# Two of the query side's feature products on GpSimd instead of VectorE, in a fused attention and two-expert-layer kernel

## The chip, the cores and the metric

The kernel runs on one core of a Trainium2 chip. The metric is the device time of one execution in microseconds (us). Three executions of the kernel before took 312.59 us in the median, 311.59 to 312.97.

## What is computed

Random-feature attention over 4 batches, 4 heads and 1088 positions, then a capacity-limited mixture of 8 experts on the 4352 tokens, then a soft mixture with 32 slots. The change lies in the attention, of which this is the reference:

```
def phi(x):
    a = np.einsum('rd,bhsd->bhsr', S1, x)
    b = np.einsum('rd,bhsd->bhsr', S2, x)
    return np.einsum('bhsi,bhsj->bhsij', a, b).reshape(*x.shape[:-1], r * r)
q_p, k_p = (phi(q), phi(k))
kv = np.einsum('bhsf,bhsd->bhfd', k_p, v)
z = np.sum(k_p, axis=2)
num = np.einsum('bhsf,bhfd->bhsd', q_p, kv)
den = np.einsum('bhsf,bhf->bhs', q_p, z)[..., None] + 1e-06
return (num / den).astype(np.float32)
```

With r = 8, each token and head has two factors of 8 numbers, a and b, and its 64 features are all products of one with the other. The expert layers that follow assign every token to an expert by its rank, one expert after the other, gather its tokens, and multiply by its two weight matrices.

## The kernel before

It is one program written engine by engine. Each engine goes through its instructions in the order of the text and waits on counting semaphores, so the order of the work is the order in which the lines stand. The 4352 tokens are 34 tiles of 128, in five groups (KGROUPS) of 8, 8, 8, 8 and 2 tiles. abg numbers the factor groups: 0 to 4 are the key groups, 5 to 9 the query groups, and NG is 5. So the second query group is n = 6 and the fourth is n = 8.

Key side. TensorE forms the factors of a group (factors, L435), ScalarE copies them from PSUM to the tile ab (copy_ab, L827), VectorE multiplies them out into the tile feats (features, L982: one multiply of 128x2048 elements, with both operands in SBUF and each broadcast along one axis), and TensorE accumulates features against values (keys_values, L447). VectorE then copies the sums out (copy_kv, copy_turned, copy_shares).

Query side. The 34 tiles are taken as 17 pairs, u = 0 to 16. For a pair TensorE transposes the features (turn_q, L493), ScalarE copies them (L857), TensorE forms the numerators (numerators, L508), and VectorE does the per-pair steps (divide, L1075): a denominator (L1081), its reciprocal (L1082), the gate shares (L1083) and, in values (L1090), the attention output x (L1094). TensorE does turn_q(u) and then numerators(u-1), with factors of a later group every fourth pair. Numerators go through four PSUM banks, so numerators(u) waits until x of pair u-4 is written. ab and feats have two buffers each, taken in turn by n. VectorE's order for this side is features(6), divide(0) to divide(3), features(7), divide(4) to divide(7) with a sum over heads for the gate (gate_sums, L1053) ahead of the last, features(8), divide(8) to divide(11), features(9), divide(12) to divide(16) with the other two sums. These lines place features(7) to features(9):

```
for u in range(PAIRS):
    if u >= 1 and (2 * (u - 1)) % AB_GROUP == AB_GROUP - 2 and NG + 2 + (2 * u) // AB_GROUP - 1 < 2 * NG:
        features(NG + 1 + (2 * u) // AB_GROUP)
    divide(u)
```

After the last sum, VectorE and TensorE go through the ranking, and the expert phases follow.

GpSimd fills constants at the start, then waits for the last key sums (L370) and fills l2s, which takes over the memory of the values (L371, L372), waits for the last factors (L373) and fills ytok, which takes over the memory of the queries (L374 to L377). Its next work is the gather of the first expert's tokens (L388). The SyncE queue stores the cleared l2s to memory (L297) ahead of the stores of x (L301).

Of the kernel before, what the change touches and what calls it, by code (L numbers as in the profile page):

```python
# [5 lines left out]
ALU = mybir.AluOpType  # L6
# [9 lines left out]
P = 128  # L16
BATCH, HEADS, SEQ, HD = 4, 4, 1088, 32
R = 8
# [41 lines left out]
AB_GROUP = 8  # L60
KGROUPS = [list(range(g, min(g + AB_GROUP, TILES))) for g in range(0, TILES, AB_GROUP)]
# [19 lines left out]
def build(nc, qT, kT, v, w_blocks, wg, wts, phi, u, out):  # L81
    with ExitStack() as ctx:
        def sb(name, shape, dt):
            return ctx.enter_context(nc.sbuf_tensor(name, shape, dt))

        def sem(name):
            return ctx.enter_context(nc.semaphore(name))
# [17 lines left out]
        ab = sb("ab", [P, 2, AB_GROUP, HEADS, 2, R], F32)  # L105
        feats = sb("feats", [P, 2, AB_GROUP, HEADS * FEAT], F32)
# [94 lines left out]
        def parts(flat, total, *sizes):  # L201
            assert sum(sizes) <= total, sizes
            at_word, views = 0, []
            for words in sizes:
# [30 lines left out]

        names = ("loaded_w loaded_wg warm_ready sit_zeroed kvt_turned kvt_ready shares_ready shares_copied "
                 "share_ready h2t_zeroed h2t_ready h2t_copied so8_ready zeroed consts vone_ready ab_ready "
                 "ab_copied feats_ready kv_ready kvt_zeroed kvz_ready feats_used qt_ready qt_copied num_ready "
                 "x_ready x_stored dve_step mask_ready above_ready counts_ready flag_ready digit_ready "
                 "above_row_ready base_ready tie_ready tieranks_ready member_ready ranks_ready onehot_ready "  # L240
                 "idx_summed listed_ready idx_picked idx_ready turn_known gathered l2_scattered xt_ready xst_copied h_ready relu_done "
# [6 lines left out]
        S = {n: sem(n) for n in names}  # L248
# [4 lines left out]

        NG = len(KGROUPS)
        PAIRS = TILES // 2
        x_rows = x_dram.rearrange("(c p) d -> p c d", p=P)
        l2_rows = l2_dram.rearrange("(p c) d -> p c d", p=P)
        out_rows = out.rearrange("(p c) d -> p c d", p=P)
        abg = [(w, g) for w in range(2) for g in range(NG)]
# [5 lines left out]
        BY_VECTOR = [n for n in range(len(OUT_BANKS)) if n not in BY_SCALAR]  # L265
        REUSED = {n: [m for m, (w1, q1, _) in enumerate(OUT_BANKS[:n]) if (w1 % 2, q1) == (w % 2, q)]
                  for n, (w, q, _) in enumerate(OUT_BANKS)}

        block = ctx.enter_context(nc.Block())

# [66 lines left out]
        def _(pool):  # L337
# [29 lines left out]
            pool.iota(rankw_i[:], pattern=[[-1, EXPERTS]], base=EXPERTS, channel_multiplier=0)\  # L367
                .then_inc(S["grid_ready"], 1)

            pool.wait_ge(S["kv_ready"], BATCH)  # L370
            pool.memset(l2s, -BIG).then_inc(S["l2s_zeroed"], 1)  # L371
            pool.memset(l2t[:, TILES:4 * PER_QUAD], 0.0).then_inc(S["l2t_padded"], 1)  # L372
            pool.wait_ge(S["ab_ready"], 2 * NG)  # L373
            pool.memset(ytok[:, :, D:YW], 1.0).then_inc(S["l2s_zeroed"], 1)  # L374
            for n, (a, z) in enumerate(((TAIL, 2 * TAIL), (2 * TAIL, P))):
# [46 lines left out]
        def _(pe):  # L422
# [70 lines left out]
            def turn_q(u):  # L493

                g, j = (2 * u) // AB_GROUP, (2 * u) % AB_GROUP
                if j == 0:
                    pe.wait_ge(S["feats_ready"], NG + g + 1)
                if u == 0:
                    pe.wait_ge(S["kvt_ready"], BATCH - 1)
                if u >= 2:  # L500
                    pe.wait_ge(S["qt_copied"], u - 1)
                for k in range(2):
                    for hp in range(2):
                        mm = pe.transpose(psum[:, 2 + u % 2, (2 * k + hp) * P:(2 * k + hp + 1) * P],
                                          feats[:, (NG + g) % 2, j + k, hp * P:(hp + 1) * P], ident[:])
                mm.then_inc(S["qt_ready"], 1)
# [15 lines left out]

            for u in range(PAIRS + 1):
                if u < PAIRS:
                    if (2 * u) % AB_GROUP == 0 and NG + 2 + (2 * u) // AB_GROUP < 2 * NG:
# [280 lines left out]
            for n in range(0, len(OUT_BANKS), 2):  # L806
# [7 lines left out]
                for step_no in range(most):  # L814
                    for w, q, tiles in pair:
                        i = step_no - (most - len(tiles))
# [9 lines left out]
        def _(act):  # L826
            def copy_ab(n):  # L827
                which, g = abg[n]
                k = len(KGROUPS[g])
                act.wait_ge(S["ab_ready"], n + 1)  # L830
                if n >= 2:
                    act.wait_ge(S["feats_ready"], n - 1)
                act.copy(ab[:, n % 2, 0:k].rearrange("p t h j r -> p (t h j r)"),  # L833
                         psum[:, n % 2, 0:k * 64]).then_inc(S["ab_copied"], 1)

            def copy_v(g):
                tiles = KGROUPS[g]
                act.wait_ge(loaded_v[g], 16)
                act.copy(vone[:, tiles[0]:tiles[-1] + 1, :, 0:HD],
                         v_sb[:, tiles[0]:tiles[-1] + 1].rearrange("p t (h d) -> p t h d", h=HEADS))\  # L840
                    .then_inc(S["vone_ready"], 1)
# [5 lines left out]
            for n in range(NG + 2):  # L847
                copy_ab(n)
                if n < NG:
                    copy_v(n)  # L850
            for u in range(PAIRS):
                if (2 * u) % AB_GROUP == 0 and NG + 2 + (2 * u) // AB_GROUP < 2 * NG:
# [118 lines left out]
        def _(dve):  # L971
# [8 lines left out]
                dve.wait_ge(S["dve_step"], count[0])  # L980

            def features(n):  # L982
                which, g = abg[n]
                k = len(KGROUPS[g])
                dve.wait_ge(S["ab_copied"], n + 1)
                if 2 <= n < NG + 1:
                    dve.wait_ge(S["feats_used"], n - 1)
                if n == NG + 1:
                    dve.wait_ge(S["kv_ready"], BATCH)
                if n >= NG + 2:  # L990
                    dve.wait_ge(S["qt_ready"], (n - NG - 1) * AB_GROUP // 2)
                src = ab[:, n % 2, 0:k].rearrange("p t h j r -> p (t h) j r")
                a = src[:, :, 0, :].unsqueeze(3).to_broadcast([P, k * HEADS, R, R])
                b = src[:, :, 1, :].unsqueeze(2).to_broadcast([P, k * HEADS, R, R])
                dve.tensor_tensor(feats[:, n % 2, 0:k].rearrange("p t (h i j) -> p (t h) i j", i=R, j=R), a, b,  # L995
                                  ALU.mult).then_inc(S["feats_ready"], 1)

            def copy_kv(b):
                dve.wait_ge(S["kv_ready"], b + 1)
# [12 lines left out]
            def copy_shares(b):  # L1012
                dve.wait_ge(S["shares_ready"], b + 1)
                dve.tensor_copy(kvz[:, 2 * b:2 * b + 2, 2 * HV:NUMW],
                                psum[:, 7, 0:4 * EXPERTS].rearrange("p (h e) -> p h e", h=2))\
                    .then_inc(S["shares_copied"], 1)
# [36 lines left out]
            def gate_sums(first, end):  # L1053

                dve.wait_ge(S["share_ready"], end // 2)
                step(dve.tensor_reduce(L[:, :, first:end], share[:, first:end].rearrange("p t h e -> p e t h"), AX.X,
                                       ALU.add))
# [12 lines left out]
            copy_shares(BATCH - 2)  # L1070
            copy_turned(BATCH - 1)
            copy_shares(BATCH - 1)
            features(NG + 1)

            def divide(u):  # L1075
                dve.wait_ge(S["num_ready"], u + 1)
                num = psum[:, 4 + u % 4, 0:4 * NUMW].rearrange("p (k d) -> p k d", d=NUMW)
                vals = num[:, :, 0:2 * HV].rearrange("p k (h d) -> p k h d", d=HV)
                den_u = den[:, u % 2].rearrange("p (k h) -> p k h", h=2)
                rden_u = rden[:, u % 2].rearrange("p (k h) -> p k h", h=2)  # L1080
                step(dve.tensor_scalar(den_u, vals[:, :, :, HD], 1e-6, None, ALU.add))  # L1081
                step(dve.reciprocal(rden[:, u % 2], den[:, u % 2]))  # L1082
                dve.tensor_tensor(share[:, 2 * u:2 * u + 2].rearrange("p t (k h) e -> p (t k) h e", h=2),  # L1083
                                  num[:, :, 2 * HV:NUMW].rearrange("p k (h e) -> p k h e", h=2),
                                  rden_u.unsqueeze(3).to_broadcast([P, 4, 2, EXPERTS]), ALU.mult)\
                    .then_inc(S["share_ready"], 1)
                if u < PAIRS - 2:
                    values(u)

            def values(u):  # L1090
                vals = psum[:, 4 + u % 4, 0:4 * NUMW].rearrange("p (k d) -> p k d", d=NUMW)[:, :, 0:2 * HV]\
                    .rearrange("p k (h d) -> p k h d", d=HV)
                rden_u = rden[:, u % 2].rearrange("p (k h) -> p k h", h=2)
                dve.tensor_tensor(x[:, 2 * u:2 * u + 2].rearrange("p t (k h d) -> p (t k) h d", k=2, h=2),  # L1094
                                  vals[:, :, :, 0:HD], rden_u.unsqueeze(3).to_broadcast([P, 4, 2, HD]),
                                  ALU.mult).then_inc(S["x_ready"], 1)

            for u in range(PAIRS):
                if u >= 1 and (2 * (u - 1)) % AB_GROUP == AB_GROUP - 2 and NG + 2 + (2 * u) // AB_GROUP - 1 < 2 * NG:
                    features(NG + 1 + (2 * u) // AB_GROUP)  # L1100
                divide(u)
                if 2 * u + 2 in (EARLY_TILES // 2, EARLY_TILES):
                    gate_sums(2 * u + 2 - EARLY_TILES // 2, 2 * u + 2)
# [240 lines left out]
            thresholds(0, 1)  # L1344
            values(PAIRS - 2)
            values(PAIRS - 1)
# [152 lines left out]
```

## Time and profile before

| what | value |
|---|---|
| the profiled execution | 312.27 us |
| its span, first to last instruction | 310.5 us |
| median of three executions | 312.59 us |
| TensorE busy | 262.7 us, 85% |
| VectorE busy | 210.6 us, 68% |
| GpSimd busy | 91.8 us, 30% |
| VectorE's ten feature products, L995 | 19.6 us |
| mean granted TensorE clock | 0.912 of full |

The span is what lies between the core's first and last instruction; the profiled execution took 1.77 us more than it. A share of busy time is a mean over stages: TensorE is nearly always busy in the attention and in the expert phases, and idle for more than half of the time in the ranking between them.

### The profile page before, as it was taken

Reading aid. Unit: us, or ns where it says so; the run is one execution under the profiler, and the core shown is the slowest. Engines: PE = TensorE matmul, PEld = TensorE weight load, DVE = VectorE, ACT = ScalarE, POOL = GpSimd, SP = SyncE. Lnnn points to the kernel's source line nnn. Section 1 sums busy time; section 2 is a strip of 40 time slices with the busy share of each in tenths; the row PEclk is TensorE's granted clock in tenths of the full one; section 3 lists DMA queues with packets and bytes.
Section 4 is the critical chain, followed back from the end, with each engine's and each line's share of the span. In section 5 each row is a group of like instructions: output and inputs, shape, how many; then the busy total and the mean of one; then the engine's idle time right before and its main releaser. Section 6 shows DMA issues by size and latency. Waiting matters only on the chain.

```text
span 310.5 us, 6921 instructions
## 1 busy us (share of the span) xinstructions
PE 262.7 (85%) x2652; PEld 208.4 (67%) x2652; DVE 210.6 (68%) x864; ACT 89.9 (29%) x214; POOL 91.8 (30%) x110
## 2 busy tenths in 40 slices
PE   8999999424334599999899899999999999999892
PEld 3999999422223377777677687687778777775381
DVE  4685689977988968888878888888884100943113
ACT  1521354100000022242252251351352443643132
POOL 6001020000004401552551641642645472032600
PEclk9999999955555579999999999999999999999997
DMA  7999942220030040140140130131133312010027
GB/s 250 414 418 426 417 172 70 68 87 1 0 135 20 20 137 0 38 144 3 38 144 6 36 135 11 39 109 37 38 100 112 106 41 79 0 76 7 9 76 287
DMA packets 14272, 33.43 MB, mean 108 GB/s; under 512 B 2720, under 2 KB 8096, under 8 KB 13216
## 3 DMA queue, kind: packets, MB, share of 16 engines
q1 hardware_dynamic: 11680, 30.20, 26.5%
q0 software_dynamic: 2560, 2.79, 3.6%
q8 instruction: 21, 0.34, 0.5%
q14 instruction: 11, 0.09, 0.1%
HBM read 26.86 MB, written 6.13 MB: 106 GB/s over the span
## 4 chain that ended last, share of the span: by engine, by line
PE 60%; DVE 17%; POOL 9%; issue 6%; DMA 5%; ACT 2%; DVEq 0%; POOLq 0%; ACTq 0%
PE psum L545 16%; PE psum L553 14%; POOL kq_sb L388 9%; PE psum L443 5%; DMA kq_sb<-x_by_token,tokens 5%; PE psum L572 4%; PE psum L636 3%; PE psum L426 3%; PE psum L458 3%; DVE feats L1181 2%; PE psum L582 2%; DVE feats L995 2%; DVE x L1094 1%; PE psum L595 1%; PE psum L758 1%
## 5 line engine op out<-in xcount | busy, mean ns | idle before, releaser
L388 POOL DMA_INDIRECT kq_sb<-x_by_token,tokens x40 | 41.3, 1032 | 106.8 <-DVE tokens L1160 91.3
L870 ACT ACTIVATE v_flat<-psum 128x544 f32<-128x544 f32 x64 | 39.9, 624 | 89.7 <-PE psum L545 89.7
L402 POOL DMA_INDIRECT slot_logits_by_token<-kq_sb,tokens x40 | 40.1, 1002 | 56.8 <-ACT kq_sb L898 24.0
L1181 DVE TENSOR_TENSOR feats<-digit_pad,steps 128x640 bf16<-128x640 int16 (+1 forms) x86 | 43.3, 537 | 0.3
L545 PE MATMUL psum<-kq_sb 128*128 128x272 f32 x128 | 39.8, 427 | 1.5 <-ACT kq_sb L863 0.9
L636 PE MATMUL psum<-mask_pad,feats 128*128 128x32 bf16 (+1 forms) x490 | 22.3, 179 | 20.9 <-DVE feats L1181 18.0
L553 PE MATMUL psum<-v_flat,kq_sb 128*128 128x272 f32 x128 | 38.9, 417 | 0.0
L545 PE MATMUL psum<-kq_sb,v_flat 128*128 128x272 f32 x128 | 37.5, 406 | 0.9 <-ACT kq_sb L915 0.7
L636 PEld LDWEIGHTS psum<-mask_pad,feats 128*128 128x128 bf16 x490 | 19.3, 99 | 27.9 <-DVE feats L1181 12.8
L553 PE MATMUL psum<-v_flat 128*128 128x272 f32 x128 | 37.6, 409 | 0.0
L545 PEld LDWEIGHTS psum<-kq_sb 128*128 128x128 f32 x128 | 23.0, 198 | 5.5 <-issue 2.4
L545 PEld LDWEIGHTS psum<-kq_sb,v_flat 128*128 128x128 f32 x128 | 22.3, 190 | 5.0 <-issue 1.9
L553 PEld LDWEIGHTS psum<-v_flat 128*128 128x128 f32 x128 | 22.3, 190 | 3.7 <-ACT v_flat L870 0.5
L553 PEld LDWEIGHTS psum<-v_flat,kq_sb 128*128 128x128 f32 x128 | 22.2, 193 | 3.5 <-issue 0.3
L995 DVE TENSOR_TENSOR feats<-ab 128x2048 f32<-128x2048 f32 (+1 forms) x10 | 19.6, 1962 | 5.0 <-ACT ab L833 4.5
L862 ACT COPY kq_sb<-psum 128x512 f32<-128x512 f32 x8 | 4.7, 585 | 55.6 <-PE psum L582 55.6
L518 PE MATMUL psum<-kvz,featsT 128*128 128x82 f32 (+1 forms) x144 | 17.4, 269 | 0.0
L443 PE MATMUL psum<-wab,kq_sb 128*128 128x64 f32 x136 | 16.6, 276 | 0.0
L518 PEld LDWEIGHTS psum<-kvz,featsT 128*128 128x128 f32 (+1 forms) x144 | 16.3, 185 | 0.4 <-issue 0.2
L1257 DVE CAST partial<-psum 128x32 f16<-128x32 f32 (+1 forms) x42 | 7.8, 185 | 12.7 <-PE psum L636 11.6
L443 PEld LDWEIGHTS psum<-wab,kq_sb 128*128 128x128 f32 x136 | 15.9, 192 | 0.3
L1376 DVE TENSOR_REDUCE rmax<-vone 128x34 f32<-128x1088 f32 x1 | 1.3, 1286 | 20.6 <-DMA vone<-slot_logits_by_token 20.6
(248 smaller groups left out, 444.8 us busy)
## 6 DMA issues: line engine op xcount, KB each, us to landing
u_sb<-u SPq DMA_DIRECT2D x8, 1024.0 KB, 19.5
kq_sb<-wts SPq DMA_DIRECT2D x8, 512.0 KB
v_flat<-wts SPq DMA_DIRECT2D x8, 512.0 KB, 4.5
kq_sb<-kT SPq DMA_DIRECT2D x4, 512.0 KB, 5.7
v_flat<-v SPq DMA_DIRECT2D x4, 512.0 KB, 7.8
kq_sb<-qT SPq DMA_DIRECT2D x4, 512.0 KB, 10.0
x_by_token<-x SPq DMA_DIRECT2D x4, 512.0 KB, 3.2
out<-x SPq DMA_DIRECT2D x2, 768.0 KB, 3.9
```

The source lines that it names most:

```text
L388: pool.indirect_dma_start(out=xg[0:rows, b, :], out_offset=None, in_=x_dram, in_offset=bass.IndirectOffsetOnAxis(ap=tokens[0:rows, which, ...
L402: pool.indirect_dma_start(out=l2_dram, out_offset=bass.IndirectOffsetOnAxis(ap=tokens[0:rows, which, b:b + 1], axis=0), in_=l2_now[0:rows, ...
L426: pe.matmul(psum[:, bank, :], ones_b[:], ones_b[:].unsqueeze(1).to_broadcast([P, 4, P]), start=True, stop=True)
L443: mm = pe.matmul(psum[:, n % 2, j * 64:(j + 1) * 64], src[:, t * P:(t + 1) * P], wab[:], start=True, stop=True)
L518: mm = pe.matmul(psum[a:z, 4 + u % 4, (2 * k + hp) * NUMW:(2 * k + hp + 1) * NUMW], featsT[:, u % 2, k, hp, a:z], kvz[:, 2 * b + hp, :], s ...
L545: mm = pe.matmul(psum[:, 2 + 2 * (f % 2) + half, 0:HALF], weights[k % 2][:, f // HALF_CHUNKS, f % HALF_CHUNKS], xsT[:, half * HALF:(half + ...
L553: mm = pe.matmul(psum[:, 6 + half, 0:HALF], weights[k % 2][:, f // HALF_CHUNKS, HALF_CHUNKS + f % HALF_CHUNKS], hT[:, f % 2, half * HALF:( ...
L572: mm = pe.matmul(psum[:, bank, at_col:at_col + OUT_WIDTH], yT[:, b * P:(b + 1) * P], ident_phi[:], start=True, stop=True)
L636: mm = pe.matmul(psum[:, 0, 0:side * EXPERTS], above[:, g * P:(g + 1) * P], mask_pad[:, :, g * side:(g + 1) * side], start=g == 0, stop=g ...
L870: act.activation(hT[:, f % 2].rearrange("p (b t) -> p b t", b=2), psum[:, 2 + 2 * (f % 2):4 + 2 * (f % 2), 0:HALF], ACT.Relu)\
L995: dve.tensor_tensor(feats[:, n % 2, 0:k].rearrange("p t (h i j) -> p (t h) i j", i=R, j=R), a, b, ALU.mult).then_inc(S["feats_ready"], 1)
L1181: dve.tensor_tensor(above[:, a * P:z * P].rearrange("p (g j c) -> p g j c", j=shape[2], c=side), digit_pad[:, a * side:z * side].rearrange ...
```

## The change

The second and the fourth query group's products (n = 6 and n = 8, BY_POOL) are issued by GpSimd, with the same multiply on the same tiles, and signal a semaphore of their own. VectorE issues the other eight. TensorE and ScalarE wait for the semaphore of the engine that writes the group.

```
+        BY_POOL = (NG + 1, NG + 3)
...
+        def feats_are_ready(engine, n):
+            if n in BY_POOL:
+                engine.wait_ge(S["feats_ready_pool"], BY_POOL.index(n) + 1)
+            else:
+                engine.wait_ge(S["feats_ready"], n + 1 - sum(m < n for m in BY_POOL))
+
+        def product_of_factors(engine, n):
+            _, g = abg[n]
+            k = len(KGROUPS[g])
+            src = ab[:, n % 2, 0:k].rearrange("p t h j r -> p (t h) j r")
+            a = src[:, :, 0, :].unsqueeze(3).to_broadcast([P, k * HEADS, R, R])
+            b = src[:, :, 1, :].unsqueeze(2).to_broadcast([P, k * HEADS, R, R])
+            return engine.tensor_tensor(feats[:, n % 2, 0:k].rearrange("p t (h i j) -> p (t h) i j", i=R, j=R), a, b,
+                                        ALU.mult)
...
-            pool.wait_ge(S["kv_ready"], BATCH)
+            def pool_features(n):
+                pool.wait_ge(S["ab_copied"], n + 1)
+                if n == NG + 1:
+                    pool.wait_ge(S["kv_ready"], BATCH)
+                else:
+                    pool.wait_ge(S["qt_ready"], (n - NG - 1) * AB_GROUP // 2)
+                product_of_factors(pool, n).then_inc(S["feats_ready_pool"], 1)
+
+            pool_features(NG + 1)
             pool.memset(l2s, -BIG).then_inc(S["l2s_zeroed"], 1)
             pool.memset(l2t[:, TILES:4 * PER_QUAD], 0.0).then_inc(S["l2t_padded"], 1)
+            pool_features(NG + 3)
             pool.wait_ge(S["ab_ready"], 2 * NG)
...
                 if j == 0:
-                    pe.wait_ge(S["feats_ready"], NG + g + 1)
+                    feats_are_ready(pe, NG + g)
...
                 if n >= 2:
-                    act.wait_ge(S["feats_ready"], n - 1)
+                    feats_are_ready(act, n - 2)
...
-            features(NG + 1)
...
-                    features(NG + 1 + (2 * u) // AB_GROUP)
+                    if NG + 1 + (2 * u) // AB_GROUP not in BY_POOL:
+                        features(NG + 1 + (2 * u) // AB_GROUP)
```

On GpSimd, behind the constants (the last of them is rankw_i), the order before is:

```order
L367 IOTA rankw_i 128x8
L371 MEMSET vone 128x1280 [waits kv_ready]
L372 MEMSET vone 128x64
L374 MEMSET kq_sb 128x40x2 [waits ab_ready]
L377 MEMSET kq_sb 32x8x128 [waits l2s_zeroed]
```

And now:

```order
L383 IOTA rankw_i 128x8
L282 TENSOR_TENSOR feats<-ab 128x2048 [waits kv_ready,ab_copied]
L395 MEMSET vone 128x1280
L396 MEMSET vone 128x64
L282 TENSOR_TENSOR feats<-ab 128x2048 [waits qt_ready,ab_copied]
L399 MEMSET kq_sb 128x40x2 [waits ab_ready]
L402 MEMSET kq_sb 32x8x128 [waits l2s_zeroed]
```

The first product stands ahead of the fill of l2s (in vone), the second ahead of the fills of ytok (in kq_sb).

On VectorE, between the steps of pair 7 and those of pair 8, the order before is:

```order
L1056 TENSOR_REDUCE L<-v_flat 128x8x14 [waits share_ready]
L1081 TENSOR_SCALAR den<-psum 128x8 [waits num_ready,dve_step]
L1082 RECIPROCAL rden<-den 128x8 [waits dve_step]
L1083 TENSOR_TENSOR v_flat<-psum,rden 128x64 [waits dve_step]
L1094 TENSOR_TENSOR x<-psum,rden 128x256
L995 TENSOR_TENSOR feats<-ab 128x2048 [waits qt_ready,ab_copied]
L1081 TENSOR_SCALAR den<-psum 128x8 [waits num_ready]
L1082 RECIPROCAL rden<-den 128x8 [waits dve_step]
```

And now:

```order
L1073 TENSOR_REDUCE L<-v_flat 128x8x14 [waits share_ready]
L1097 TENSOR_SCALAR den<-psum 128x8 [waits num_ready,dve_step]
L1098 RECIPROCAL rden<-den 128x8 [waits dve_step]
L1099 TENSOR_TENSOR v_flat<-psum,rden 128x64 [waits dve_step]
L1110 TENSOR_TENSOR x<-psum,rden 128x256
L1097 TENSOR_SCALAR den<-psum 128x8 [waits num_ready]
L1098 RECIPROCAL rden<-den 128x8 [waits dve_step]
```

The product of group n = 8 is gone from between them, so pair 8 follows pair 7 directly; n = 6 is gone in the same way from ahead of pair 0.

## Rows read from the trace of the kernel before

**Rows 1.** Busy time by stretch: length, then busy us of each engine, TensorE clock, DMA
```profile
30.00:40.00 10.00, 10.00 (x93) 9.90 (x93) 5.52 (x18) 3.90 (x7) 0.57 (x2) 1.00 1.01 417
40.00:50.00 10.00, 9.60 (x92) 9.19 (x90) 9.62 (x24) 4.36 (x8) 2.07 (x3) 1.00 0.37 125
```
**Rows 2.** Chain of work that ended last, 15 to 70 us: start, length, what
```profile
39.08 0.87 PE psum L518 x8
...
40.96 2.20 DVE feats L995
...
47.77 2.20 DVE feats L995
```

**Rows 3.** Timeline 28 to 44 us: start, length, engine, line, tiles, [idle before]
```profile
28.71 0.58 ACT L833 COPY ab<-psum 128x512 f32<-128x512 f32 x1 [4.23 <-PE psum L443]
...
29.32 1.16 POOL L371 MEMSET vone<- 128x1280 f32 x1 [23.42 <-PE psum L458]
...
30.51 0.33 SPq L297 DMA_DIRECT2D slot_logits_by_token<-vone  x1
...
32.96 2.28 DVE L995 TENSOR_TENSOR feats<-ab 128x2048 f32<-128x2048 f32 x1
...
35.16 0.16 DVE L1081 TENSOR_SCALAR den<-psum 128x8 f32<-128x8 f32 x1
...
38.36 0.48 PEld L504 LDWEIGHTS psum<-ident_phi,feats 128*128 128x128 f32 x4
...
39.97 0.17 DVE L1081 TENSOR_SCALAR den<-psum 128x8 f32<-128x8 f32 x1 [2.03 <-PE psum L518]
...
40.99 24.73 SPq L301 DMA_DIRECT2D x_by_token<-x  x5
...
42.54 0.60 PE L504 MATMUL psum<-ident_phi,feats 128*128 128x128 f32 x4
...
43.51 0.23 DVE L1083 TENSOR_TENSOR v_flat<-psum,rden 128x64 f32<-128x64 f32 x1
```

**Rows 4.** Timeline 46 to 59 us
```profile
46.85 0.60 PE L504 MATMUL psum<-ident_phi,feats 128*128 128x128 f32 x4
...
48.15 0.60 PE L504 MATMUL psum<-ident_phi,feats 128*128 128x128 f32 x4
...
49.89 0.16 DVE L1081 TENSOR_SCALAR den<-psum 128x8 f32<-128x8 f32 x1
...
50.03 0.66 PE L504 MATMUL psum<-ident_phi,feats 128*128 128x128 f32 x4 [0.43 <-DVE feats L995]
...
50.79 0.16 DVE L1081 TENSOR_SCALAR den<-psum 128x8 f32<-128x8 f32 x1
...
55.83 1.96 PE L518 MATMUL psum<-kvz,featsT 128*128 128x82 f32 x16
...
58.36 0.16 DVE L1081 TENSOR_SCALAR den<-psum 128x8 f32<-128x8 f32 x1
```

**Rows 5.** GpSimd's work, by line: shapes, count, busy us, mean ns
```profile
L411 POOL MEMSET x<- 128x2056 f32 x1 | 1.8, 1817 | 0.0
...
L349 POOL IOTA steps<- 128x128 int16 x1 | 0.5, 486 | 0.0
...
L351 POOL IOTA steps<- 128x128 int16 x1 | 0.4, 433 | 0.0
...
L344 POOL TENSOR_SCALAR_AFFINE_SELECT ident_phi<-ones_f 128x128 f32<-128x128 f32 x1 | 0.3, 283 | 0.0
...
L340 POOL MEMSET ones_f<- 128x128 f32 x1 | 0.2, 204 | 0.0
```

**Rows 6.** Busy time by stretch, as in rows 1, around the fall and rise of the clock
```profile
61.50:61.70 0.20, 0.00 (x0) 0.00 (x0) 0.20 (x1) 0.00 (x0) 0.00 (x0) 0.63 0.00 0
...
109.00:110.00 1.00, 1.00 (x14) 0.88 (x13) 0.28 (x2) 0.62 (x1) 0.00 (x0) 0.50 0.00 0
...
112.50:113.00 0.50, 0.50 (x3) 0.34 (x3) 0.50 (x2) 0.00 (x0) 0.00 (x0) 0.75 1.03 418
```

More of the change, by code:

```diff
@@ L237, in build @@
                  "share_ready h2t_zeroed h2t_ready h2t_copied so8_ready zeroed consts vone_ready ab_ready "
-                 "ab_copied feats_ready kv_ready kvt_zeroed kvz_ready feats_used qt_ready qt_copied num_ready "
+                 "ab_copied feats_ready feats_ready_pool kv_ready kvt_zeroed kvz_ready feats_used qt_ready qt_copied num_ready "
                  "x_ready x_stored dve_step mask_ready above_ready counts_ready flag_ready digit_ready "
@@ L982, in features @@
             def features(n):
-                which, g = abg[n]
-                k = len(KGROUPS[g])
                 dve.wait_ge(S["ab_copied"], n + 1)
@@ L987, in features @@
                     dve.wait_ge(S["feats_used"], n - 1)
-                if n == NG + 1:
-                    dve.wait_ge(S["kv_ready"], BATCH)
                 if n >= NG + 2:
                     dve.wait_ge(S["qt_ready"], (n - NG - 1) * AB_GROUP // 2)
[L992 to L996, printed above, removed]
+                product_of_factors(dve, n).then_inc(S["feats_ready"], 1)
             def copy_kv(b):
```

## The prediction

> **What bounds the kernel now.** I read the busy time by stretch first, to see which engine is full where the change lies, then the chain of work that ended last, then the timeline of the places where one engine hands over to the other.
>
> From 30 to 40 us TensorE is busy without a gap, while VectorE has 5.52 us of work in 10. From 40 to 50 us VectorE is full with 9.62 [rows 1]. The chain says the same: it runs through TensorE until the numerators of pair 3 at 39.08 us, then changes to VectorE, on which it stays to the end of the attention. Two products lie on it with 2.20 us each, those that start at 40.96 (group 7) and at 47.77 (group 8) [rows 2]. The handover is seen at 39.97, where VectorE's first step of pair 3 starts after 2.03 us of idleness with TensorE as the releaser [rows 3]. So of the two products that leave VectorE, the one of group 6 at 32.96 us [rows 3] lies ahead of that wait and off the chain, and the one of group 8 is on it.
>
> **The change, part by part.** The sum is made against the profiled execution, 312.27 us. The median of the runs is 0.32 above it, which I add at the end.
>
> *VectorE loses group 6.* It loses 2.28 us at 32.96. The steps of pair 0, now at 35.16, start earlier, but pair 3 still waits for numerators that TensorE, full until then, delivers at 39.97 [rows 3]. All that is saved becomes a longer wait there. Gain 0.
>
> *GpSimd gains group 6.* It is released when ScalarE has copied the factors, 28.71 + 0.58 = 29.29, and the last key sums are in, 29.32, where the fill of l2s starts now [rows 3]. TensorE wants it for its first transposes of group 6 at 38.36 [rows 3]. So it may take 9.0 us before TensorE waits.
>
> *What a product costs on GpSimd.* No row shows GpSimd reading two operands. From below: filling 2056 elements takes 1.82 us, and a product writes as many. Reading adds to it: a select of 128 elements, which reads one operand, takes 283 ns where a fill of as many takes 204, so 79 ns for 128 elements, or 1.26 us for 2048. With two operands read, 1.82 + 2 x 1.26 = 4.3 us. From above: the dearest row for each element is the first IOTA, 486 ns for 128, so 7.8 us for 2048 [rows 5]. I take 4.3 us, because it is built from rows of the same type of data, and keep 1.8 and 7.8 for the range. GpSimd's own first product then ends at 33.6, with 4.7 us to spare.
>
> *What stands behind it on GpSimd.* The two fills of l2s move from 29.3 to about 33.6. The SyncE queue's store of the cleared l2s, issued at 30.51, moves to about 35. Behind it in that queue stand the stores of x, which start at 40.99 because they wait for VectorE [rows 3], so there are 6 us of cover. The fills of ytok end some 3 us later than now; GpSimd's next work comes at 96 us. Cost 0.
>
> *VectorE loses group 8.* It loses 2.20 us on the chain. Pair 8 could start at about 47.7 instead of 49.89. From there VectorE needs 0.90 us for a pair (50.79 less 49.89) and TensorE 1.30 (48.15 less 46.85) [rows 4], so VectorE soon overtakes and waits for numerators: what sets the end is now TensorE. How much earlier is TensorE? It waited for group 8 at 50.03, after 0.43 us of idleness. Without that wait its transposes of pair 12 follow pair 11's at 48.15 + 1.30 = 49.45, 0.58 earlier. The last numerators then end at 55.83 + 1.96 - 0.58 = 57.21 instead of 57.79, and pair 16 starts 0.04 behind them, at 57.25. Before it started at 58.36 [rows 4]. So the gain is 58.36 - 57.25 = 1.11 us, half of the 2.20. VectorE alone could have been there at 56.2; the other half is lost in waiting.
>
> *GpSimd gains group 8.* It is released when pair 7's transposes have read the buffer, 42.54 + 0.60 = 43.14 [rows 3], so at about 43.2, and takes 4.3 us, to 47.5. TensorE wants it at 49.45: 1.9 us of cover. The term of 1.11 is thus the same for any product up to 6.2 us. It is zero where the product ends at 50.5, which is 7.3 us. At the upper end, 7.8, the kernel loses 0.5.
>
> *Waits moved to the other semaphore.* ScalarE's copy of group 8's factors waits for the product of group 6, at 33.6; its factors come only at 38.6. Nothing.
>
> *Behind the attention.* Everything from the last sum on follows VectorE and shifts by 1.11. One thing need not shift: TensorE's granted clock fell to 0.5 (1.2 instead of 2.4 GHz) at about 61.6, after TensorE had stood still, and came back at about 112.75, after it had been busy without a gap from 109 [rows 6]. If the rise stays where it is while the work comes earlier, 1.11 us of TensorE's work at half speed is gained only by half: 0.56 lost. If it comes right with the unbroken work at 109, half of the 3.75 us until the rise is gained: 1.9. I take no shift of one against the other.
>
> Sum: 312.27 - 1.11 = 311.16, and with 0.32 for the median **311.5 us**, 0.35% below 312.59. About 0.5%, 1.56 us, is what a measurement can tell from no change.
>
> **The rivals.**
>
> *VectorE's per-pair steps wait for GpSimd's reads (slower).* If the two engines get in each other's way in SBUF, VectorE's share step of pair 4 at 43.51 [rows 3], which reads the reciprocal from SBUF, is held until the second product ends at 47.5: 4.0 us later than now. The missing product gives back 2.2, and pair 16 starts at 58.36 + 4.0 - 2.2 = 60.2, behind TensorE's last numerators. Time 312.59 + 1.8 = 314.4. It decides from a hold of 2.2 us on (slower than before). For it: no row has GpSimd reading beside VectorE, and 9 of VectorE's 12 steps in pairs 4 to 6 read SBUF. Against: they read at most one operand there, the other coming from PSUM. The Trainium skill (SBUF — State Buffer, "Who interferes with whom") has it that a VectorE instruction with two SBUF inputs and a GpSimd instruction that reads SBUF block each other for the whole instruction, and that one with a single SBUF input doesn't. By that rule the only VectorE instruction at risk is the product of group 7, which is over at 40.96 + 2.20 = 43.16 [rows 2], as GpSimd's begins; no run here shows it yet. Chance 0.13.
>
> *GpSimd's product is long.* Between 6.2 and 7.8 us the gain goes to nothing and a loss of 0.5: 311.5 to 313.1. For it: the IOTA row, and the broadcast operands. Against: IOTA computes what it writes, where a product only multiplies. Chance 0.12.
>
> *The first product pays for a first use.* TensorE waits once it takes over 9.0 us. The rows speak against any such price: the first IOTA took 486 ns, the second 433 [rows 5]. The Trainium skill (GPSIMD Engine Reference, "Instruction dispatch") tells of some 6 us at the first call of freshly loaded GpSimd code. By that the first product would take about 10.3 us, TensorE would wait 1.3, and the time would be 312.8 (an estimate from that page). Chance 0.05.
>
> *More than forecast.* The clock comes back earlier against the work, up to the 1.9 us above: 309.6 to 311. Chance 0.07.
>
> **How the numbers follow.** The forecast has 0.63, from 310.5 to 312.5: 0.56 either way for the clock, and the runs' own spread of about 0.7 (311.59 to 312.97 before). A part of it, 0.18, lies beyond 1.56 us of gain; 0.45 doesn't. Faster: 0.18 + 0.07 = 0.25. Slower: 0.10 of the first rival, whose other 0.03 is a shorter hold. Same: 0.45 + 0.12 + 0.05 + 0.03 = 0.65. The range from 310.2 to 313.2 holds the forecast, the long product and the first use; it leaves out most of the held steps and of the earlier clock.
>
> **What would show each step.** GpSimd's two products as two rows of about 4.3 us from 29.3 and from 43.2. VectorE without a product between pairs 7 and 8, pair 8 at about 47.7, its per-pair rows as long as before, and idleness with TensorE's numerators as releaser ahead of pairs 10, 11, 13 and 16. TensorE's transposes of pair 12 at 49.45 without a wait. The chain on TensorE again behind 49 us. The last pair at 57.25. The prediction is wrong if the share step of pair 4 lasts or waits microseconds, if TensorE waits for a product of GpSimd, or if pair 16 starts early and the rest of the kernel doesn't follow.

## The result and the profile after

The changed kernel took 310.09 us in the median of six executions (309.68 to 310.98), against 311.97 for six of the kernel before: a ratio of 0.9942, 95% interval 0.9918 to 0.9965, so 1.9 us faster. That is below the predicted range (310.2 to 313.2) by 0.1 us, and nearer to twice the predicted gain of 1.11 us than to it. Two more comparisons of the same two kernels, made with the experiments, gave 0.9967 (0.9947 to 0.9988) and 0.9966 (0.9946 to 0.9987): 1.0 to 1.1 us. The predicted ratio was 0.9964 (1.11 of 312.27 less). The section on the prediction comes back to this.

The profiled execution of the changed kernel took 309.88 us, with a span of 308.2. This is its timeline around the places that the prediction speaks of (start, length, engine, line, tiles, idle before and its releaser):

```profile
29.42 3.71 POOL L282 TENSOR_TENSOR feats<-ab 128x2048 f32<-128x2048 f32 x1 [23.53 <-ACT ab L858]
...
34.26 0.33 SPq L313 DMA_DIRECT2D slot_logits_by_token<-vone  x1
...
38.37 0.48 PEld L529 LDWEIGHTS psum<-ident_phi,feats 128*128 128x128 f32 x4
...
39.98 0.17 DVE L1097 TENSOR_SCALAR den<-psum 128x8 f32<-128x8 f32 x1 [2.08 <-PE psum L543]
...
43.30 3.72 POOL L282 TENSOR_TENSOR feats<-ab 128x2048 f32<-128x2048 f32 x1 [8.97 <-PE psum L529]
43.52 0.22 DVE L1099 TENSOR_TENSOR v_flat<-psum,rden 128x64 f32<-128x64 f32 x1
...
47.70 0.16 DVE L1097 TENSOR_SCALAR den<-psum 128x8 f32<-128x8 f32 x1
...
49.45 0.60 PE L529 MATMUL psum<-ident_phi,feats 128*128 128x128 f32 x4
...
50.94 0.17 DVE L1097 TENSOR_SCALAR den<-psum 128x8 f32<-128x8 f32 x1 [0.30 <-PE psum L543]
...
55.20 1.96 PE L543 MATMUL psum<-kvz,featsT 128*128 128x82 f32 x16
...
57.19 0.17 DVE L1097 TENSOR_SCALAR den<-psum 128x8 f32<-128x8 f32 x1
```

Both products are on GpSimd and take 3.7 us. Pair 3 waits for TensorE at the same place as before, 39.98 instead of 39.97 [rows 3]. The share step of pair 4, at 43.52, runs inside the second product and is no longer than it was (0.22 against 0.23 us). Pair 8 starts at 47.70 instead of 49.89, TensorE's transposes of pair 12 at 49.45 without a wait instead of 50.03 after one, and pair 16 at 57.19 instead of 58.36 [rows 4].

The busy time by stretch answers to rows 1: TensorE is now full from 40 to 50 us too, and GpSimd has what VectorE gave up.

```profile
30.00:40.00 10.00, 10.00 (x93) 9.90 (x93) 3.60 (x17) 3.90 (x7) 4.32 (x3) 1.00 1.00 414
40.00:50.00 10.00, 10.00 (x98) 9.74 (x97) 9.39 (x32) 4.36 (x8) 5.73 (x4) 1.00 0.37 119
```

The chain of work that ended last stays on TensorE to the end of the attention, where before it changed to VectorE at 39.97 [rows 2]:

```profile
54.92 0.44 PE psum L529 x4
55.36 1.81 PE psum L543 x16
57.17 0.02 issue
57.19 0.18 DVE den L1097
```

So much for 1.17 us; the two profiled spans differ by 2.39. Where the rest of this pair's difference came from is seen in TensorE's rows in the expert turns. First the kernel before, then the changed one: the first products of the first network, and the next turn's transposes behind it.

```profile
107.05 2.15 PE L545 MATMUL psum<-kq_sb 128*128 128x272 f32 x4 [0.93 <-ACT kq_sb L863]
...
130.78 0.77 PE L582 MATMUL psum<-ident_phi,kq_sb 128*128 128x128 f32 x5 [0.70 <-DMA kq_sb<-x_by_token,tokens]
```

```profile
105.83 2.15 PE L570 MATMUL psum<-kq_sb 128*128 128x272 f32 x4 [0.93 <-ACT kq_sb L888]
...
128.43 0.77 PE L607 MATMUL psum<-ident_phi,kq_sb 128*128 128x128 f32 x5 [0.61 <-DMA kq_sb<-x_by_token,tokens]
```

The network begins 1.22 us earlier, as the attention ended earlier. The next turn begins 2.35 earlier: from one row to the other it took 23.73 us before and 22.60 now, though no instruction in between was touched. The granted clock says why (busy time by stretch, columns as in rows 1):

```profile
109.00:110.00 1.00, 1.00 (x10) 0.67 (x8) 0.45 (x4) 0.00 (x0) 0.00 (x0) 0.78 0.94 172
110.00:111.00 1.00, 1.00 (x7) 0.84 (x6) 0.97 (x5) 0.62 (x1) 0.00 (x0) 1.00 0.92 360
```

A mean of 0.78 between 0.5 and 1.0 puts the rise from 1.2 to 2.4 GHz at 109.44. Before it was at 112.75 [rows 6]. The work moved by 1.2 us and the rise by 3.3, so it came 3.61 us behind the network's first product instead of 5.70. Those 2.09 us at full instead of half speed are worth about 1.04 us to a TensorE that is busy throughout; with the wait for the gathered rows at the turn's end, 0.61 instead of 0.70, that is the 1.13 by which the network got shorter. That holds for this pair of executions; more of them follow below.

Of what is left, the seven later turns took 0.72 us less, and the end of the kernel gave 0.68 back. There TensorE now waits for the load of the slot logits, by its row in the timeline; the kernel before had no wait in that place, at 298.97.

```profile
296.72 1.21 PE L821 MATMUL psum<-ident_phi,vone 128*128 128x128 f32 x9 [0.75 <-DMA vone<-slot_logits_by_token]
```

### The profile page after: what moved, and what is told of

It reads as the page before. It is cut to its first block, busy times and chain, and to the rows that moved or that the text cites. A ratio compares the mean times of both kernels' runs of the same rounds, so it can differ in the third digit from the quotient of the medians.

```text
span 308.2 us, 6921 instructions
## 1 busy us (share of the span) xinstructions
PE 261.6 (85%) x2652; PEld 207.8 (67%) x2652; DVE 206.8 (67%) x862; ACT 89.9 (29%) x214; POOL 99.1 (32%) x112
## 4 chain that ended last, share of the span: by engine, by line
PE 62%; DVE 11%; POOL 10%; DMA 7%; issue 6%; ACT 2%; DVEq 0%; POOLq 0%; ACTq 0%; SPq 0%
PE psum L570 16%; PE psum L578 14%; POOL kq_sb L413 9%; PE psum L468 5%; PE psum L543 5%; DMA kq_sb<-x_by_token,tokens 4%; PE psum L597 4%; PE psum L661 3%; PE psum L483 3%; PE psum L451 3%; PE psum L529 2%; DVE feats L1198 2%; PE psum L607 2%; DMA vone<-slot_logits_by_token 2%; PE psum L620 1%
## 5 line engine op out<-in xcount | busy, mean ns | idle before, releaser
L282 DVE TENSOR_TENSOR feats<-ab 128x2048 f32<-128x2048 f32 (+1 forms) x8 | 15.1, 1881 | 5.0 <-ACT ab L858 4.6
L282 POOL TENSOR_TENSOR feats<-ab 128x2048 f32<-128x2048 f32 x2 | 7.4, 3714 | 32.5 <-ACT ab L858 23.5
```

What stands on the lines that cost most here:

```text
L282: return engine.tensor_tensor(feats[:, n % 2, 0:k].rearrange("p t (h i j) -> p (t h) i j", i=R, j=R), a, b, ALU.mult)
```

## The experiments

Two theories were put against each other. Theory A: the attention ends 1.2 us earlier by the product of group 8 alone, and what else was gained is the clock, whose rise comes at one of a few steps and not with the work. Theory B: what else was gained lies elsewhere, in group 6 or in the expert turns, whatever the clock does. Each kernel was timed in several rounds beside the kernel before, on the same chip. The kernel before took 311.15 us in the median of 33 executions (beside the changed kernel again, group 8, groups 6 to 8 and the longer delay), 311.20 of 29 (beside group 6, the shorter delay and TensorE kept busy) and 311.57 of 29 (beside the filled gaps and the changed kernel a third time).

**The changed kernel again** (no edit).

> The changed kernel once more, as the reference for the runs beside it. Both theories: about 1.9 us faster than before. Theory A (the attention ends 1.17 us earlier, and the rest of the gain is TensorE's clock, which comes back in a jump): its clock rises near 109.5 us again, about 3.3 us earlier than before's 112.8, while the attention ends only 1.2 earlier. Theory B (the rest lies in the expert phases, whatever the clock does): the rise may lie anywhere, and the time doesn't go with it.

Measured: 310.31 us, ratio 0.9967 (0.9947 to 0.9988), 1.0 us faster. The rise was at 108.89, 3.26 us behind the network's first product. Both theories had expected the 1.9 us of the first comparison again, and it didn't come again. So the theories' numbers for the whole time, here and below, start from a gain that is larger than what is left to explain.

**Only group 8 on GpSimd.**

```
-        BY_POOL = (NG + 1, NG + 3)
+        BY_POOL = (NG + 3,)
```

with features(NG + 1) back in its place on VectorE.

> The change with the fourth query group's product alone on GpSimd; the second's is back on VectorE. Theory A: the second group's product lay beside TensorE's work, so pair 16 starts at 57.2 us as in the changed kernel, the clock rises at 109.5, and the whole is as fast as the changed kernel (1.9 us faster than before, within 0.4). Theory B (the rest comes from the second group's move, by way of the later store of l2s or VectorE's freed time): only 1.2 us faster than before.

Measured: 310.46 us, 0.9980 (0.9954 to 1.0005). That is not distinct from the changed kernel beside it, nor, as the interval reaches 1, from the kernel before: 0.7 us faster in the medians, under both theories' numbers. So the time decides nothing, and the timeline has to. In it the last copy of key sums and pair 16 stand where they stand in the changed kernel (29.30 and 57.19 there):

```profile
29.30 0.59 DVE L1021 COPY kvT<-psum 33x128 f32<-33x128 f32 x2
...
57.20 0.17 DVE L1100 TENSOR_SCALAR den<-psum 128x8 f32<-128x8 f32 x1
```

The clock rose at 108.90 (109.5 was expected), 3.02 us behind the network's first product.

**Only group 6 on GpSimd.**

```
-        BY_POOL = (NG + 1, NG + 3)
+        BY_POOL = (NG + 1,)
...
-            pool_features(NG + 3)
```

> The change with the second query group's product alone on GpSimd; the fourth's is back on VectorE. Theory A: as before, within 0.3 us: pair 16 starts at 58.4 us, the clock rises near 112.8. Theory B, as for the run with the fourth group alone: 0.7 us faster than before.

Measured: 311.96 us, 1.0024 (1.0002 to 1.0046): no gain, which rules out theory B's 0.7 us. From the last key sums to pair 16 it takes 57.39 - 28.31 = 29.08 us, and in the kernel before 58.36 - 29.29 = 29.07:

```profile
28.31 0.59 DVE L1018 COPY kvT<-psum 33x128 f32<-33x128 f32 x2
...
57.39 0.15 DVE L1096 TENSOR_SCALAR den<-psum 128x8 f32<-128x8 f32 x1
```

The expected rise near 112.8 was at 110.92, because this execution ran earlier from the start; 4.90 us behind the network's first product. That the interval lies a little above 1 has no row that explains it.

**Groups 6, 7 and 8 on GpSimd.**

```
-        BY_POOL = (NG + 1, NG + 3)
+        BY_POOL = (NG + 1, NG + 2, NG + 3)
...
+            pool_features(NG + 2)
             pool_features(NG + 3)
```

> The change with the third query group's product on GpSimd too, so that VectorE has only the first and the last of the query side. Theory A: TensorE sets the end of the attention already, so pair 16 starts at 57.2 us again, and the time is that of the changed kernel within 0.4 us, though VectorE has 2.2 us less to do. A rival (VectorE still sets the end in part): pair 16 starts up to 0.6 us earlier.

Measured: 310.90 us, 0.9983 (0.9960 to 1.0006), so nothing on top of the change; it took 0.6 us more than the changed kernel beside it, within the intervals. VectorE loses another 2.28 us and waits for it: pair 4, which followed a product before, now waits for numerators.

```profile
40.86 0.17 DVE L1098 TENSOR_SCALAR den<-psum 128x8 f32<-128x8 f32 x1 [0.49 <-PE psum L544]
```

From the last key sums to pair 16 it is 56.59 - 28.70 = 27.89 us, the changed kernel's 57.19 - 29.30 = 27.89. TensorE sets the end.

In thirteen traces, experiments below included, this distance takes two values: 29.07 to 29.08 us in the four kernels with group 8's product on VectorE, 27.88 to 27.90 in the nine with it on GpSimd. The attention's gain is 1.19 us.

**A delay of 1.06 us, and one of 0.53, ahead of the ranking in the changed kernel.**

```
             gate_sums(EARLY_TILES, TILES)
+            for _ in range(2):
+                gate_sums(EARLY_TILES, TILES)
```

(once more instead of twice for the shorter one)

> The changed kernel with the last sum over heads done three times instead of once, 1.06 us of VectorE's time between the attention and the ranking (the output is the same). Theory A: the work comes almost as late as in before, so the clock rises near 112.8 again, and the whole is 1.6 to 2.1 us slower than the changed kernel beside it, that is within 0.3 us of before. Theory B: a shift of 1.06 us is a shift of 1.06 us; 0.8 us faster than before.

> The changed kernel with the last sum over heads done twice, 0.53 us of VectorE's time ahead of the ranking. Theory A: the rise is at 109.5 or at 112.8 and nowhere between; with the first the whole is 0.2 to 0.5 us slower than the changed kernel, with the second 1.4 to 2.2. Theory B: 0.53 slower, with the rise shifted by as much.

Measured: 311.68 us with the longer, 1.0015 (0.9991 to 1.0040), and 311.16 with the shorter, 0.9997 (0.9972 to 1.0021). By the ratios the delays cost 0.48% and 0.30% against the changed kernel's 0.9967, 1.5 and 0.9 us, each with some 1 us of uncertainty (the shorter one was timed on another chip than that 0.9967): between the theories' numbers both times, so they decide nothing by their times. Theory A's places for the rise failed as worded: it came at 110.97 with the longer delay and at 111.11 with the shorter, neither near 109.5 nor near 112.8. What did stay is the length of the stretch at half speed, 51.2 us in both, as in the kernel before (112.75 less 61.55).

**TensorE kept busy through the ranking**, in the kernel before and in the changed one, to hold the clock up.

```
+            keep_warm(3, 24)
             pe.wait_ge(S["loaded_phi"], 16)
...
                     fill(WHILE_DIGIT[l])
+                    if not network:
+                        keep_warm(3, 4)
```

> The kernel before, with idle TensorE kept busy: 24 matmuls of 512 columns on constants between the attention and the ranking, and 4 at each level of the first two expert turns, behind the level's last product (results unused). If the granted clock then stays at full speed through the ranking, TensorE's part of it gets shorter, and by theory A the 1.9 us that the late rise can cost are gone too: 2 to 5 us faster than before. If the extra work stands in the way of the ranking, up to 3 us slower. It is the reference for the next.

> The same matmuls in the changed kernel. If the clock doesn't fall in either of the two, it can't add to their difference. Theory A: the difference between this and the kernel before with the same matmuls is the attention's 1.17 us, 0.9 to 1.5. Theory B: the difference stays near 1.9 us, 1.6 to 2.3.

Measured: 314.87 us, 1.0114 (1.0074 to 1.0154), and 312.72, 1.0063 (1.0032 to 1.0094), slower instead of faster. The clock fell all the same, later (67.08 and 64.81 instead of 61.6), and the matmuls stood in the way of the ranking: the network's first product came at 109.33 and 107.92 instead of 107.05 and 105.83. The premise didn't hold, and the difference of the two, 0.5% with intervals of 0.3 to 0.4% on each, tells nothing apart.

**TensorE's gaps filled just ahead of the first network**, in both kernels.

```
                     fill(WHILE_DIGIT[l])
+                    if i == 1 and l != 2:
+                        keep_warm(3, 3 if l == 3 else 2)
...
+                if i == 1:
+                    keep_warm(3, 3)
                 if listing:
                     turn_rows(i - 1)
+                if i == 1:
+                    keep_warm(7, 2)
```

> The kernel before, with TensorE's gaps in the second expert turn filled: 2 or 3 matmuls of 512 columns on constants (0.43 us each at 1.2 GHz) in each gap of 0.9 us or more ahead of the first expert's network, results unused. Theory A (the clock's rise comes at one of a few steps fixed by the execution's start, and waits for TensorE to be busy without a gap): the rise comes ahead of 109 us instead of 5.7 after the network's begin, and the whole gets 1.5 to 2.7 us faster than before. Theory B (the clock's rise isn't what the time hangs on): within 0.5 us of before, or slower by what the matmuls delay.

> The same matmuls in the changed kernel. Theory A: the rise comes as early against the network's begin as in the run with the same matmuls in the kernel before, so the difference of the two is the attention's 1.2 us (0.8 to 1.6), and this is the fastest version: 2.5 to 4 us faster than before. Theory B: no faster than the changed kernel, 1 to 1.9 us faster than before.

Measured: the kernel before with them took 310.85 us, 0.9977 (0.9948 to 1.0006), less than expected and not distinct from the kernel before; its profiled execution had the rise 3.93 us behind the network's first product, not ahead of it:

```profile
105.00:109.00 4.00, 3.92 (x20) 2.29 (x18) 2.41 (x14) 1.30 (x3) 0.00 (x0) 0.50 0.02 6
109.00:110.00 1.00, 1.00 (x9) 0.67 (x7) 0.32 (x4) 0.00 (x0) 0.00 (x0) 0.55 0.72 193
```

The changed kernel with them took 308.54 us, 0.9924 (0.9899 to 0.9949), the fastest version of all, 0.42% below the changed kernel beside it (0.9966; each ratio is known to 0.2 or 0.25%, the difference to 0.33%). There the rise came with the network's first product; busy time by stretch:

```profile
103.00:105.90 2.90, 2.58 (x9) 1.22 (x7) 2.73 (x10) 0.68 (x2) 1.13 (x1) 0.50 0.02 4
105.90:107.00 1.10, 1.02 (x5) 0.78 (x5) 0.99 (x6) 0.00 (x0) 0.00 (x0) 0.97 0.02 7
```

and its first products take 1.16 us where they took 2.15, so that the next turn begins 21.19 us behind them:

```profile
106.02 1.16 PE L570 MATMUL psum<-kq_sb 128*128 128x272 f32 x4
...
127.21 0.77 PE L607 MATMUL psum<-ident_phi,kq_sb 128*128 128x128 f32 x5 [0.70 <-DMA kq_sb<-x_by_token,tokens]
```

The difference between the two kernels with the same matmuls is 0.5% (0.9924 over 0.9977), 1.7 us with some 1.2 of uncertainty either way: it agrees with the attention's 1.2 and doesn't prove it. Theory A's forecast that the rise comes equally early in both failed in these two traces: from 85 us to the network TensorE's rows lie within 0.1 us of one another, and yet the rise came at -0.05 us in the one and at 3.93 in the other. What differed is the fall, at 61.60 and at 58.69.

**The changed kernel a third time.**

> The changed kernel a third time, beside the two. Theory A: 0.8 to 1.9 us faster than before by how many of its executions get the early rise; in those that list a higher mean clock (0.915 and more) the time is lower by 0.5 us or more than in the others. Theory B: no relation between an execution's mean clock and its time.

Measured: 310.27 us, 0.9966 (0.9946 to 0.9987). Three of its 12 executions list 0.915 or more, with a median of 309.16 against 310.28 of the others. Over the 28 timed executions of the changed kernel the means are 309.85 (10 of them) and 310.44 (18), 0.6 us apart with a standard error of 0.25. That looks like theory A, but the other runs don't bear it out: with group 8 alone the means are 310.64 (5) and 310.57 (7), with group 6 alone 311.86 (3) and 311.90 (9), with the shorter delay 311.34 (2) and 311.11 (10).

The mean clock is also a poor mark of an early rise. It contains a second fall at the end, when TensorE has no work left: at 307.3 us before and at 304.0 in the changed kernel's first profile, so 3.2 and 4.2 us at half speed that cost nothing. The run with group 8 alone had its rise at 3.02 and its second fall at 303.5, and lists 0.914. A stretch of 51.2 us at half speed leaves a mean of 0.917 at most (25.6 of about 310 us lost), so only 0.918 and more speaks for a shorter one. By this mark:

| kernel | executions at 0.918 and more |
|---|---|
| before | 0 of 91 |
| only group 6 | 0 of 12 |
| changed | 6 of 28 |
| only group 8 | 5 of 12 |
| groups 6 to 8 | 0 of 12 |
| changed, delay 0.53 and 1.06 | 2 and 0 of 12 |
| gaps filled, before and changed | 7 and 9 of 12 |

Taken together, the three kernels whose attention ends 1.2 us earlier have 11 of 52, the two whose attention ends as before have none of 103; so the earlier attention does make a shorter stretch more frequent, and filled gaps do so more. But the six of the changed kernel took 310.14 us in the mean and the other 22 took 310.25: what an early rise is worth in the whole time, these executions don't show.

What the rise is worth to the first network is read inside the traces, from the network's first product to the next turn's transposes; beside it, how long the stretch at half speed was:

| kernel | rise behind the network's first product, us | to the next turn, us | at half speed, us |
|---|---|---|---|
| gaps filled, changed | -0.05 | 21.19 | 44.4 |
| only group 8 | 3.02 | 22.47 | 47.8 |
| changed, again | 3.26 | 22.61 | 47.8 |
| changed, first profile | 3.61 | 22.60 | 47.8 |
| gaps filled, before | 3.93 | 22.78 | 51.2 |
| kept busy, changed | 4.67 | 23.25 | 47.8 |
| only group 6 | 4.90 | 23.36 | 51.2 |
| delay 1.06 | 4.99 | 23.31 | 51.2 |
| delay 0.53 | 5.34 | 23.47 | 51.2 |
| kept busy, before | 5.53 | 23.70 | 47.8 |
| groups 6 to 8 | 5.57 | 23.83 | 51.2 |
| changed, third | 5.66 | 23.63 | 51.2 |
| before | 5.70 | 23.73 | 51.2 |

Every microsecond that the rise comes later costs this stretch 0.44 us (2.54 over 5.75), in whatever kernel; the rows lie within 0.2 us of that line. The stretch at half speed had one of three lengths in thirteen traces. That is what remains of theory A's steps: the rise has no fixed places, but it comes a fixed time or another behind the fall. The changed kernel stands in the table at 3.3, 3.6 and 5.7, so it isn't the kernel alone that sets the rise, but the execution too.

To sum up: the attention's 1.19 us, by group 8 alone, is shown; that the rise sets the length of the first network is shown inside the traces; that the clock added anything to the gain over many executions isn't, since the two longer comparisons gave 1.0 and 1.1 us, no more than the attention's part.

## Why the prediction was right or wrong

**The attention: right, step by step.** Group 6 gave nothing, as forecast, and the run with group 6 alone shows it. Group 8 gave 1.19 us where the sum said 1.11, half of the 2.20 that VectorE lost, because TensorE became the bound; the run with three groups shows that the other half can't be had from VectorE. Pair 16 was forecast at 57.25 and came at 57.19, TensorE's transposes of pair 12 at 49.45 and came at 49.45.

**GpSimd's price: somewhat too high, without consequence.** The step was 4.3 us, and a product took 3.71. The sum is flat up to 6.2 us. The Trainium skill (GPSIMD Engine Reference, "Elementwise — side-by-side cycle accounting") gives 4497 ns for an add of as many elements; here a multiply with broadcast operands took 3714, and the measurement decides.

**The rivals.** VectorE's steps didn't wait for GpSimd's reads: 0.22 us for the share step inside the product. This agrees with the rule of the Trainium skill (SBUF — State Buffer, "Who interferes with whom"): one operand in SBUF, no block. What it says of two operands no run here shows, since group 7's product ended before GpSimd's began. The first use cost nothing: the first product began 0.12 us after ScalarE's copy of the factors had ended (28.72 + 0.58) and took 3.71 us, the second 3.72. The long product didn't come.

**What failed: the clock, and the base.** The step "I take no shift of one against the other" put the clock's term at 0. In the profiled execution the rise came 2.09 us earlier against the work, and the first network took 1.13 us less, 1.04 of it by the clock; that is the rival "more than forecast", which had a chance of 0.07. Early rises aren't confined to that execution (the second profile had its rise at 3.26), and other executions of the same kernel have none: the third profile had its rise at 5.66, 0.04 from where the kernel before had it, and its first network took 23.63 us where that took 23.73. So the other side of the prediction's reckoning, a rise that stays while the work comes earlier and takes back 0.56, shows in no trace of the change. The prediction's bound for a rise that comes right with the work was too small as well: it took TensorE's work to be unbroken only from 109 us, but the network's first product is at 107.05, with TensorE busy for 1.95 of the 2 us up to 109, so that a rise that comes with it is worth 2.5 us by the table and not 1.9. A term for the clock should have been in the sum with a range of its own, rather than in a rival.

The other part is the base: the forecast of 311.5 started from 312.27 and 0.32, that is from a median of three executions, 312.59. In the comparison itself the kernel before took 311.97, and its later medians are 311.2 to 311.6; single executions lie between 309.4 and 314.1. Of the 1.4 us between 311.5 and 310.09 this base makes 0.6: the right ratio on 311.97 is 310.85. The other 0.8 us is little more than the interval's own 0.7 either way. The clock made 1.04 us in the one pair of traces, but what it made in the six executions isn't known, and in the two longer comparisons, 0.9967 and 0.9966, nothing is left over the forecast 0.9964. That the first comparison showed 1.9 us and the two later ones 1.0 and 1.1 is within their intervals. What makes the executions of one kernel with one and the same mean clock differ by 2 us and more stays open; the waits for gathered rows and for the last load of slot logits differ between the traces, but no run isolated them.

## What to carry to other kernels

Moving work off an engine gains what the next bound leaves: compute when the other engine would have delivered without the wait, and take the smaller gain, here half. When a kernel has a stretch at the low clock, look at where the rise lies in several profiled executions of both kernels before a gain is put down to the change: here the same kernel had it at 3.3, 3.6 and 5.7 us. It is worth trying whether cheap matmuls in TensorE's gaps ahead of a dense stretch bring the rise forward (here 0.42% on top of the changed kernel, and 0.23% that isn't clear of noise on the kernel before). With a spread of 1% between executions, a forecast is better made as a ratio than from a median of three.

## What the runs showed of the hardware

TensorE's clock fell between 58.7 and 67.1 us, behind the end of the attention, and rose again between 106.0 and 114.9. The stretch at half speed between the two lasted 51.2 us in seven of thirteen traces, 47.8 in five and 44.4 in one, and no other length. In twelve of them the rise came 3.0 to 5.7 us behind the network's first product; in one of the two with the gaps filled from 85 us on it came with that product (105.97). In the first network the price of the low clock is 0.44 us for each microsecond.

The start of an execution isn't fixed: VectorE's copy of the last key sums started between 28.03 us and 29.37 in the thirteen traces, while the distances from there to pair 16 agreed to 0.02 within either kind of kernel.

A GpSimd multiply of two broadcast 128x2048 f32 operands took 3.71 us, 1.6 times VectorE's 2.28, and VectorE's per-pair steps beside it, with one operand in SBUF, were no longer than without it (0.22 us against 0.23 for the share step).
